# Late requests for w_out's factors, second scores with tokens on the partitions, and the first batch's weights cut straight from PSUM

**Profiler page.** How to read it: one execution, slowest core, us unless ns; L and a number is a source line. 1 busy time by engine, 2 the same in 40 slices (tenths; PEclk the granted TensorE clock), 3 DMA queues, 4 the chain that set the end, 5 groups by cost and what they waited for, 6 DMA issues and landing times.

```text
span 1495.4 us, 26417 instructions
## 1 busy us (share of the span) xinstructions
PE 1468.2 (98%) x10232; PEld 1313.7 (88%) x10232; DVE 848.3 (57%) x1591; ACT 785.3 (53%) x1610; POOL 784.1 (52%) x837
## 2 busy tenths in 40 slices
PE   5998999999999999999999999999999999999999
PEld 3887888989898888998988888989888888889887
DVE  3797687869778786988734433342252343324222
ACT  3754445454454545445555755564565565556544
POOL 1786676667566665767544434334344344343342
PEclk8999999999999999999999999999999999999999
DMA  8969879898888987796573453453336336335341
GB/s 306 326 223 331 286 251 335 272 294 281 271 274 264 316 271 228 253 304 221 166 254 113 143 189 107 140 183 127 121 121 205 104 100 232 99 120 170 99 138 53
DMA packets 162764, 309.75 MB, mean 207 GB/s; under 512 B 14160, under 2 KB 102224, under 8 KB 162640
## 3 DMA queue, kind: packets, MB, share of 16 engines
q0 software_dynamic: 48240, 163.34, 33.8%
q1 hardware_dynamic: 114400, 144.72, 28.7%
HBM read 263.45 MB, written 44.56 MB: 206 GB/s over the span
## 4 chain that ended last, share of the span: by engine, by line
PE 95%; DVE 3%; ACT 1%; issue 1%; DMA 1%; SPq 0%; DVEq 0%; ACTq 0%
PE bank L567 88%; PE bank L651 3%; PE bank L618 1%; PE bank L601 1%; PE bank L581 1%; PE bank L590 1%; PE bank L628 1%; DVE yl_raw L987 1%; PE bank L639 1%; DMA k_in<-kT 0%; DVE wy_raw L1022 0%; DVE xl L1041 0%; DVE g_lo L967 0%; DVE yl_raw L973 0%; DVE x L1006 0%
## 5 line engine op out<-in xcount | busy, mean ns | idle before, releaser
L1177 POOL TENSOR_TENSOR g3l<-g3l_raw,g3h 128x384 fp32r<-128x384 f32 x192 | 198.9, 1036 | 430.6 <-ACT g3h L887 430.3
L1052 DVE TENSOR_TENSOR total<-bank,kept 128x384 f32<-128x384 f32 x192 | 107.0, 557 | 469.1 <-PE bank L567 242.3
L1132 POOL TENSOR_TENSOR yl<-yl_raw,yh 128x576 fp32r<-128x576 f32 x168 | 242.4, 1444 | 132.8 <-ACT yh L829 132.0
L567 PE MATMUL bank<-yh,wy 128*128 128x288 f32 x1344 | 305.7, 303 | 4.8 <-issue 3.0
L567 PEld LDWEIGHTS bank<-yh,wy 128*128 128x128 f32 x1344 | 225.6, 189 | 31.7 <-issue 31.2
L567 PE MATMUL bank<-a_hi,g_hi 128*128 128x288 f32 x768 | 230.7, 300 | 4.8 <-DVE a_lo L1025 2.4
L567 PE MATMUL bank<-wo3h,g3l 128*128 128x512 f32 x576 | 227.8, 396 | 0.0
L567 PE MATMUL bank<-xh,wi_lo 128*128 128x384 f32 x672 | 227.3, 338 | 0.0
L567 PE MATMUL bank<-xh,wi_hi 128*128 128x384 f32 x672 | 227.3, 338 | 0.0
L567 PE MATMUL bank<-a_hi,g_lo 128*128 128x288 f32 x768 | 227.2, 296 | 0.0
L567 PE MATMUL bank<-a_lo,g_hi 128*128 128x288 f32 x768 | 227.0, 296 | 0.0
(11 more groups left out here) (97 smaller groups left out, 2622.8 us busy)
## 6 DMA issues: line engine op xcount, KB each, us to landing
wy<-wy_scratch POOLq DMA_DIRECT2D x147, 512.0 KB, 4.7
w_raw<-w_gate SPq DMA_DIRECT2D x48, 512.0 KB, 4.8
w_raw<-w_val SPq DMA_DIRECT2D x48, 512.0 KB, 6.2
wi_hi<-w_scratch POOLq DMA_DIRECT2D x47, 512.0 KB, 4.0
wi_lo<-w_scratch POOLq DMA_DIRECT2D x47, 512.0 KB, 4.7
wi_hi<-w_scratch POOLq DMA_DIRECT2D x47, 384.0 KB, 5.4
wi_lo<-w_scratch POOLq DMA_DIRECT2D x47, 384.0 KB, 6.0
wy_scratch<-wy SPq DMA_DIRECT2D x21, 512.0 KB, 8.2
```

The costliest lines, as they stand in the source:

```text
L567: done = e.matmul(out, a, b, start=first and c == 0, stop=last and c == n - 1, skip_group_check=again)
L1052: e.tensor_tensor(total[t % 2][:, :], sums[k != 1][:, 0:TT], kept[(0, 2, 1, 3)[k]][:, :], ALU.add).then_inc(sems["sum"], 1)
L1132: e.tensor_tensor(yl[c][:, :, :], y[c][:, :, :], yh[c][:, :, :].bitcast(F32), ALU.subtract).then_inc(sems["yl"], 1)
L1177: e.tensor_tensor(gl[t % GR][:, :], ramp_raw[t % GR][:, :], gh[t % GR][:, :].bitcast(F32), ALU.subtract).then_inc(sems["gl"], 1)
```

**Timings so far.**

| | before |
|---|---|
| time, median of 3 (range) | 1495.93 us (1494.59 to 1495.95) |
| profiled execution | 1497.61 us, span 1495.4 us |
| TensorE busy | 1468.2 us (98%), granted clock 0.994 |
| VectorE / ScalarE / GpSimd busy | 848.3 / 785.3 / 784.1 us |
| HBM, mean over the span | 206 GB/s |

**Reference program.**

```python
def sm_attn(qq, kk, vv):
    s = scale * np.matmul(qq, kk.transpose(0, 1, 3, 2))
    s = s - np.max(s, axis=-1, keepdims=True)
    a = np.exp(s)
    a = a / (np.sum(a, axis=-1, keepdims=True) + 1e-09)
    return np.matmul(a, vv)
p_packed = sm_attn(p, k, v)
out = sm_attn(q, p_packed, p_packed)
x = out.transpose(0, 2, 1, 3).reshape(B * S, H * D)
g = x @ w_gate                                    # 512 x 1536
x = (g * sigmoid(g) * (x @ w_val)) @ w_out        # w_out 1536 x 512
h = x @ w_in                                      # 512 x 2048
g = np.where(h >= 1, h, np.where(h <= -1, 0, (h + 1) ** 2 / 4))
return g @ w2_out                                 # 2048 x 512
```

**Modification.**

- GpSimd's requests for stored factors come three slots after the product that frees the buffer while that buffer's own factor was made in the kernel, and one slot after it later on. Before, they came one slot after it throughout. Two makings (18, 19) change places, and one mix moves by one slot.
- The second scores are multiplied with queries as weights and the packed values of two heads, in a block matrix with zeros off its blocks, as the moving operand. They come out with tokens on the partitions; the products with packed values as weights, their copies to SBUF and the transposes are gone. The packed values are copied by two instructions, one for each half of the partitions.
- For batch 0 the turned attention weights are cut into high and low parts straight from PSUM, in three groups of tokens, instead of from a copy in SBUF in two halves. ScalarE writes the high part, VectorE the low part.

```diff
...
-MIXED_WY = ((7, 1, 0), (8, 1, 1), (8, 1, 2), (11, 1, 3), (18, 2, 0), (20, 2, 1), (22, 2, 2), (23, 2, 3))
+MIXED_WY = ((7, 1, 0), (8, 1, 1), (8, 1, 2), (11, 1, 3), (18, 2, 0), (20, 2, 1), (22, 2, 2), (24, 2, 3))
 MADE_WY = ((0, 0), (1, 5), (2, 6), (3, 1), (4, 2), (5, 3), (7, 4), (9, 7), (10, 8), (11, 9), (12, 12), (13, 13), (13, 10),
-           (15, 11), (17, 14), (21, 15), (23, 16), (24, 17), (25, 18), (26, 19), (27, 20))
+           (15, 11), (17, 14), (21, 15), (23, 16), (24, 17), (25, 19), (26, 18), (27, 20))
...
-            "pack_T": (("pp_ready", x + 1),),
-            "scores2": (("s2_kept", 2 * k + 1), ("s2_kept", 2 * k + 2)),
+            "pack_T": (("pp_ready", 2 * x + 2),),
             "back": (("centered2", k2 + 1),),
-            "turn2": (("at_kept", k2 + 1),),
+            "turn2": (("a_lo", k2 + 1),) if x == 0 else (("at_kept", k2 + 1 - GROUPS),),
...
-        stage("scores2", 0, 0), stage("scores2", 0, 1)
...
         self.build()
-        stage("back", 0, 2), stage("turn2", 0, 0), stage("exp2", 0, 2), stage("norm2", 0, 2), stage("turn2", 0, 1)
-        put("cut_a", 0, 0)
+        stage("back", 0, 2), stage("turn2", 0, 0), stage("exp2", 0, 2), put("cut_a", 0, 0)
+        stage("norm2", 0, 2), stage("turn2", 0, 1)
+        put("cut_a", 0, 1)
...
-                                  (6, "pack_T", 0), (7, "scores2", 0), (8, "scores2", 1), (10, "back", 0),
+                                  (6, "pack_T", 0), (10, "back", 0),
...
-            at[0][:0] = ("turn2", 0, 2), ("cut_a", 0, 1)
+            at[0][:0] = ("turn2", 0, 2), ("cut_a", 0, 2)
...
-        for slot, m, k in MIXED_WY if r == 0 else ():
-            at[slot].append(("mix_wy", m, k))
+        for slot, m, k in MIXED_WY:
+            if slot // SLOTS == r:
+                at[slot % SLOTS].append(("mix_wy", m, k))
...
-        self.late += [("load_wy", i + RING_Y)] if NY_W <= i + RING_Y < 7 * NY else []
+        if NY_W <= i + RING_Y < 7 * NY:
+            self.late.append((self.now + (1 if i >= NY_W else 3), "load_wy", i + RING_Y))
         if g % CHUNKS == CHUNKS - 1 and PRODUCTS_Y[c] in ("P7", "P4"):
-            self.late.append(("send_x3", g // CHUNKS, int(PRODUCTS_Y[c] == "P4")))
+            self.late.append((self.now + 1, "send_x3", g // CHUNKS, int(PRODUCTS_Y[c] == "P4")))
 
     def after_hidden(self, s):
 
-        late, self.late = self.late, []
-        for args in late:
-            self.put(*args)
+        self.now = s
+        for due, *args in self.late:
+            if due <= s:
+                self.put(*args)
+        self.late = [args for args in self.late if args[0] > s]
...
-        s2T = [right(f"s2T{n}", [P, S], F32, two) for n in range(2)]
+        two.enter_context(nc.sbuf_tensor("upper_gap", [P, 2 * S - 2 * P], F32, side="right"))
...
-        pp = ring("pp", 2, [P, NP, M], F32, one)
+        pp = ring("pp", 2, [P, NP, 2, M], F32, one)
...
-                elif name == "scores2":
-                    x, h = args
-                    ps = take(j), take(j + 1)
-                    q.wait_ge(f"q_in{h}", 16 * (x + 1))
-                    q.wait_ge("pp_ready", x + 1)
-                    for t in range(NP):
-                        for par in range(2):
-                            rows = slice(par * D, par * D + D)
-                            done = e.matmul(ps[par][t * M:(t + 1) * M, 0:HALF], pp[x % 2][rows, t, :],
-                                            q_in[rows, t, h * HALF:(h + 1) * HALF], start=True, stop=True)
-                    done.then_inc(sems["s2"], 1)
                 elif name == "back":
                     x, g = args
                     ps = take(j)
-                    q.wait_ge("s2_kept", 4 * x + (2 if g == 0 else 4))
+                    q.wait_ge("q_in0", 16 * (x + 1))
+                    if g:
+                        q.wait_ge("q_in1", 16 * (x + 1))
+                    q.wait_ge("pp_ready", 2 * x + 2)
                     for c, at in enumerate(tiles_of(g)):
-                        for par in range(2):
-                            to = (2 * c + par) * P
-                            done = e.transpose(ps[:, to:to + P], s2T[par][:, at:at + P], ident[:, :])
+                        both = ps[:, 2 * c * P:2 * (c + 1) * P].rearrange("p (r m) -> p r m", r=2)
+                        for t in range(NP):
+                            done = e.matmul(both[:, :, t * M:(t + 1) * M], q_in[:, t, at:at + P], pp[x % 2][:, t],
+                                            start=True, stop=True)
                     done.then_inc(sems["back"], 1)
...
-                    q.wait_ge("pp_ready", x + 1)
+                    q.wait_ge("pp_ready", 2 * x + 2)
...
-                            done = e.matmul(ps[par][t * M:(t + 1) * M, :], pp[x % 2][rows, t, :], w[rows, t, :],
+                            done = e.matmul(ps[par][t * M:(t + 1) * M, :], pp[x % 2][rows, t, par, :], w[rows, t, :],
                                             start=True, stop=True)
...
-                        q.wait_ge("a_lo", HALVES * r + n + 1)
+                        q.wait_ge("a_lo", GROUPS + HALVES * (r - 1) + n + 1 if r else 2 + n)
...
-                elif name == "scores2":
-                    x, h = args
-                    q.wait_ge("back", GROUPS * x)
-                    q.wait_ge("s2", 2 * x + h + 1)
-                    for par in range(2):
-                        e.activation(s2T[par][:, h * HALF:(h + 1) * HALF], bank[(j + par) % NBANK][:, 0:HALF], ACT.Copy
-                                     ).then_inc(sems["s2_kept"], 1)
...
                     if g == GROUPS - 1:
                         turned = turned[:, :, at - OVER:P]
-                    e.activation(a_raw[x % 2][:, :, at:min(at + n * P, S)], turned, ACT.Copy
-                                 ).then_inc(sems["at_kept"], 1)
+                    to, done = (a_raw, "at_kept") if x else (a_hi, "a_hi")
+                    e.activation(to[x % 2][:, :, at:min(at + n * P, S)], turned, ACT.Copy).then_inc(sems[done], 1)
...
-                elif name == "cut_a":
+                elif name == "cut_a" and args[0]:
                     x, n = args
                     q.wait_ge("gate_val", 2 * SLOTS * (x - 1))
-                    q.wait_ge("at_kept", GROUPS * x + 2 + n)
+                    q.wait_ge("at_kept", GROUPS * (x - 1) + 2 + n)
                     tokens = slice(n * HALF, (n + 1) * HALF)
...
+            for n in range(2):
+                e.memset(pp[n][:, :, :, :], 0.0).then_inc(sems["pp_zero"], 1)
...
-                    e.tensor_copy(pp[x % 2][:, :, :], bank[j % NBANK][:, 0:P].rearrange("p (t m) -> p t m", t=NP)
-                                  ).then_inc(sems["pp_ready"], 1)
+                    q.wait_ge("back", GROUPS * (x - 1))
+                    q.wait_ge("pp_zero", 2)
+                    for par in range(2):
+                        rows = slice(par * D, par * D + D)
+                        e.tensor_copy(pp[x % 2][rows, :, par, :], bank[j % NBANK][rows, 0:P].rearrange("p (t m) -> p t m", t=NP)
+                                      ).then_inc(sems["pp_ready"], 1)
...
-                elif name == "cut_a" and args == [0, 0]:
-                    q.wait_ge("a_hi", 1)
-                    e.tensor_tensor(a_lo[0][:, :, 0:HALF], a_raw[0][:, :, 0:HALF], a_hi[0][:, :, 0:HALF].bitcast(F32), ALU.subtract
+                elif name == "cut_a" and args[0] == 0:
+                    x, g = args
+                    n, at = len(tiles_of(g)), 2 * g * P
+                    q.wait_ge("a_hi", g + 1)
+                    tokens = slice(at, min(at + n * P, S))
+                    turned = bank[turned_in[g] % NBANK][:, 0:KA * n * P].rearrange("p (k c) -> p k c", k=KA)
+                    if g == GROUPS - 1:
+                        turned = turned[:, :, at - OVER:P]
+                    e.tensor_tensor(a_lo[x][:, :, tokens], turned, a_hi[x][:, :, tokens].bitcast(F32), ALU.subtract
                                     ).then_inc(sems["a_lo"], 1)
...
-                elif name == "cut_a" and args != [0, 0]:
+                elif name == "cut_a" and args[0]:
                     x, n = args
-                    q.wait_ge("a_lo", HALVES * x + n)
-                    q.wait_ge("a_hi", HALVES * x + n + 1)
+                    q.wait_ge("a_lo", GROUPS + HALVES * (x - 1) + n)
+                    q.wait_ge("a_hi", GROUPS + HALVES * (x - 1) + n + 1)
                     tokens = slice(n * HALF, (n + 1) * HALF)
                     e.tensor_tensor(a_lo[x % 2][:, :, tokens], a_raw[x % 2][:, :, tokens], a_hi[x % 2][:, :, tokens].bitcast(F32), ALU.subtract
                                     ).then_inc(sems["a_lo"], 1)
...
-                    q.wait_ge("s2", 2 * x)
+                    q.wait_ge("back", GROUPS * x)
...
```

More of the change, by code:

```diff
@@ L80, in __init__ @@
         self.built = self.loaded = 0
-        self.late = []
+        self.late, self.now = [], 0
         self.head()
@@ L237, in round @@
         at, behind = self.plan(r), self.behind(r)
```

(8 more changed lines are left out.)

**Effect.** Change in run time: +1.7%.

The changed kernel takes 1522.47 us (median, 1519.64 to 1523.15), the kernel before beside it 1495.93 us: ratio 1.0174, 95% interval 1.0163 to 1.0185. It is slower by 26.5 us, outside the predicted range, and slower where a gain was forecast.

What follows compares the result with a forecast made beforehand. It took the kernel to be bound by TensorE, busy for 98% of the span. From 1496 us it took 5 us for the GpSimd wait and 2 us for the head, added 2 us of TensorE work: 1491 us, range 1485 to 1502.

Steps and rivals of the forecast that it cites:

- a wait of GpSimd near 147 us: Request for a w_out factor: GpSimd stands 3.56 us, TensorE 3.03 us, then runs at a slower pace; 5 us expected back.
- 2 us less in the head: Head: one copy leaves the wait for the attention's low half, the scores' copy to SBUF leaves the chain; 2 us saved.
- 2 us more of TensorE work: Second scores and transposes: TensorE's own work grows 0.3 us per batch, about 2 us for seven batches.
- the opening one: Whole kernel: TensorE is busy for 98% of the span, so only its work, its idleness and the serial head count.
- 62 ns for each of 40 instructions: New second scores: 20 float32 products on full 128x128 weights, priced from the pack's quarter weights, 2.5 us per batch.
- the 2.2 us counted: TensorE work removed per batch: 32 score instructions, about 1.2 us, and ten transposes, about 1.0 us.
- The prediction's own counter-case: Second scores: full-width float32 weights load at about 110 ns, 15 us more in all, about 1504 us; slower had chance 0.21.
- the wait for the low half: Head: TensorE waits 2.37 us for the low half of the attention; one copy was to fall out of it.
- requests three slots later meet stores that have mostly landed: GpSimd's requests for w_out's factors: scratch copies would mostly have landed by then, giving 5 us back.

**Why the prediction was wrong.**

The prediction gave 1491 us: 5 us back from a wait of GpSimd near 147 us, 2 us less in the head, and 2 us more of TensorE work. Measured were 1522.5 us against 1495.9 us.

**The main cause was not in the sum at all.** The request for the next batch's queries kept its place in slot 9 of the sync queue's order, but its wait moved from the second scores (slot 8) to the last of the three new score stages (slot 16). The queue runs in order, and in the first round it stood 25.7 us behind this request. The next rows of w_out are queued there: they were asked for at 98.95 us instead of 81.12 us, ScalarE waited 11.70 us for them with the tanh of the slot behind it, and TensorE stood 10.04 us. With the request moved behind the last scores, and nothing else undone, the kernel took 1507.6 us instead of 1522.5 us; with that one wait added to the kernel before, it took 1508.4 us instead of 1495.4 us. Against the kernel before measured beside each, this is 13 to 14 of the 26.5 us. The step that failed is the opening one, that only TensorE work, TensorE idleness and the head count, as it was then carried out: it counted the idle times that the trace already showed, put new ones at nothing without a reason, and did not ask which new wait the moved semaphore would make in a queue that other transfers share. The changed line was in the diff, and the slots of both waits were in the order.

**TensorE's price of the second scores was mis-sized.** The prediction took 62 ns for each of 40 instructions from the pack (the product that makes the packed values), whose weights are a quarter wide: 2.5 us per batch and 0.3 us more than before. Measured are 108 ns, so 4.3 us per batch, and 1.52 us more per full round (88.84 against 87.32 us, the request for queries being out of the way). What left was worth 2.6 us per batch by the chain of a full round, not the 2.2 us counted. The prediction's own counter-case, a slower kernel at about 1504 us, had the right mechanism and nearly the number: full-width float32 weights at about 110 ns, read off the transposes, whose weights are also 128x128. Two runs show that it is the width of the weights; that their loading takes the time is the nearest reading of it. With 128 moving columns instead of 64 in three of four products, 16 instructions still took 1.73 us; with weights cut into quarters, 64 instructions for the same work took 1.03 us, and the kernel fell from 1507.6 to 1495.0 us, level with the kernel before. In these 12.6 us a full round is 1.42 us shorter (88.84 against 87.42 us), and the head 3.9 us, where a pace that rose earlier had a part. So the pack's price holds for the pack's weight shape: the quarters met it, at 16 ns each. The Trainium skill, "TensorE: Matmul & The Clock Gate", section "LDWEIGHTS (loading the stationary operand)", prices a weight load by its columns, at columns / 1.2 ns: 107 ns for 128, and this trace agrees with 108 ns from one instruction to the next at full clock. By the same formula, as an estimate, four loads of 32 columns would take 107 ns too; here the run measured 64 ns, so it does not hold for the quarters, nor for the head, where whole weights took 221 ns. The same page, section "Weight-path perf modes — Fast Weight Load (FWL) and DoubleRow", says that the faster load is not taken for float32 weights; no run here changed the type.

**The head got longer, not shorter.** A copy did leave the wait for the low half, which fell from 2.37 to 1.64 us. But TensorE runs there at about half its later pace (12 products in 3.22 us, later in 1.78 us), products on full-width weights cost 221 ns an instruction, and the first gate product started at 33.53 instead of 31.39 us. With quarter weights it started at 29.83 us, in part because the pace rose earlier, and the wait for the low half was 2.10 us. The cut from PSUM was not run alone. Starts of this product in kernels with the old scores lie between 30.0 and 31.4 us, so a gain of a microsecond there is not shown.

**The late requests gave nothing that can be measured.** Predicted were 5 us. In the kernel before, with these alone, the time was 1494.1 us against 1495.4 us, and the interval of the ratio, 0.9983 to 1.0003, includes no change and excludes a gain of 5 us. TensorE's wait was still 2.22 us, where it was 3.03. The step that failed is that requests three slots later meet stores that have mostly landed. Those stores leave the sync queue at 138.1 us behind the next batch's keys, and GpSimd is released at 147.2 us; GpSimd waits for no slot, so it reached the later request all the same 11 us too early, and the low part of y stood behind it. By these rows the cost lies in when the store leaves and lands, which a later request does not change. Sending the store earlier was not tried, so that this would end the wait is not shown.

Together: the blocked request (14.3 us) and full-width weights (12.6 us, with the head's pace in it) make 26.9 us by the two runs that take them out one after the other, and the kernel without both stands at 0.9998 of before (0.9989 to 1.0007). Taken together, the rest of the change shows neither gain nor loss.

**What to carry to other kernels.**

When a change replaces the event that a transfer waits for, look up where both events stand in the schedule and what is queued behind the transfer; a wait that moves by eight slots in an in-order queue should take the request with it. Price a matmul by the row with the same weight shape, not the same moving shape: here narrow float32 products on wide weights took the same time with 64 or 128 moving columns, and cutting the weights into column quarters can pay even with four times the instructions. To delay a request, tie it to what it waits for, not to a slot that its engine may reach early.

**What the runs showed of the hardware.**

- Float32 products on 128x128 weights took 108 ns per instruction at full clock, with 64 or 128 moving columns alike (16 in 1.73 us); four on 128x32 weights, one for each column quarter, took 64 ns together (64 instructions in 1.03 us). Why four quarters go faster than one whole is open.
- After the 10.04 us of idleness TensorE's granted clock was at the lower of its two levels (0.51 in the stretch, so 1.2 instead of 2.4 GHz): 24 products took 6.07 us, where 24 such products took 3.17 to 3.43 us elsewhere.
